# Attention tiles issued in groups of two: scores, a value run, then the transposes of both tiles

### What is the reference?

```python
# q, k, v: (2, 8, 768, 64); proj: (64, 6)
q_bits = (q @ proj > 0); k_bits = (k @ proj > 0)          # 6 hash bits for each row
mask = bucket(q_bits)[:, :, :, None] == bucket(k_bits)[:, :, None, :]
scores = where(mask, (q @ k.T) / sqrt(64), -1e9)
attn = exp(scores - max(scores)); attn /= attn.sum(-1) + 1e-9
x = (attn @ v) as (1536, 512)
logits = x @ w_gate                                       # 8 experts
expert, gate = argmax(logits), softmax(logits)[expert]
out = gate * (relu(x @ w1[expert]) @ w2[expert])          # w1: (8, 512, 1024), w2: (8, 1024, 512)
```

### What does the change do?

The twelve tiles of a pair go by twos. On TensorE both tiles' scores are issued back to back, then a value run, then the transposes of the tile two back and of the tile one back, with a preparation unit, the hash bits or a tail between the two transposes; of the two preparation units in a group the first now stands before the value run. VectorE takes both maxima first and then the copies and the low parts; ScalarE takes an exponential, a high part and a copy for each of the two tiles. The waits themselves are unchanged.

```diff
--- before.py
+++ after.py
@@ -493,16 +493,23 @@
                 act.activation(xT_half[half][:], pv_ps[:, 0:HALF], ACT.Copy).then_inc(s.xT_ready, 1)
 
             def pair(i, par, prev=True, prev_warm=True, warm=True, nxt=True):
-                for t in range(TILES):
+                for t in range(0, TILES, 2):
                     if prev and t in (2, 8):
                         xT_copy(i - 1, t // 8, prev_warm)
+                    exp(i, t, par, warm)
+                    if nxt and t < UNITS:
+                        prep_high(i + 1, t, prep_ps)
                     if t >= 2:
                         pT1_copy(i, t - 2, warm)
                     elif prev:
-                        pT1_copy(i - 1, TILES - 2 + t, prev_warm)
+                        pT1_copy(i - 1, TILES - 2, prev_warm)
+                    exp(i, t + 1, par, warm)
                     if nxt and t < UNITS:
-                        prep_high(i + 1, t, prep_ps)
-                    exp(i, t, par, warm)
+                        prep_high(i + 1, t + 1, prep_ps)
+                    if t >= 2:
+                        pT1_copy(i, t - 1, warm)
+                    elif prev:
+                        pT1_copy(i - 1, TILES - 1, prev_warm)
 
             def gate_exps(u):
                 act.wait_ge(s.exps_in, u + 1)
@@ -671,21 +678,28 @@
                               rowsum_eps[:]).then_inc(s.sums_ready, 1)
 
             def pair(i, par, prev=True, prev_warm=True, warm=True, nxt=True, route=None):
-                for t in range(TILES):
-                    if t in (2, 5) and route is not None:
-                        route(t // 3)
-                    if nxt and t == UNITS + 2:
-                        masks(i + 1)
-                    if prev and t in (TILES - 3, TILES - 1):
-                        tail(i - 1, t // (TILES - 1))
+                for t in range(0, TILES, 2):
+                    if t in (4, 8) and route is not None:
+                        route(t // 4 - 1)
                     maximum(i, t)
+                    maximum(i, t + 1)
                     if t >= 2:
                         pT0_copy(i, t - 2, warm)
                     elif prev:
-                        pT0_copy(i - 1, TILES - 2 + t, prev_warm)
+                        pT0_copy(i - 1, TILES - 2, prev_warm)
                     if nxt and t < UNITS:
                         prep_low(i + 1, t, prep_ps)
-                    if prev and t == UNITS:
+                    if prev and t in (TILES - 4, TILES - 2):
+                        tail(i - 1, t // (TILES - 2))
+                    if t >= 2:
+                        pT0_copy(i, t - 1, warm)
+                    elif prev:
+                        pT0_copy(i - 1, TILES - 1, prev_warm)
+                    if nxt and t < UNITS:
+                        prep_low(i + 1, t + 1, prep_ps)
+                    if nxt and t == UNITS + 0:
+                        masks(i + 1)
+                    if prev and t == 2:
                         sums(i - 1, 1 - par)
 
             def w1_low(e):
@@ -991,24 +1005,27 @@
                 last.then_inc(s.pos_ready, 1)
 
             def pair(i, par, prev=True, prev_warm=True, warm=True, nxt=True, tails=True, route=False):
-                for t in range(TILES):
-                    if route and t == 1:
+                for t in range(0, TILES, 2):
+                    if route and t == 2:
                         pe.wait_ge(s.tail_read, i * 2 - 2)
                         for u in range(2 * B - 2):
                             positions(u)
                     scores(i, t, par, warm)
-                    if prev and t == 1:
+                    scores(i, t + 1, par, warm)
+                    if nxt and t < UNITS:
+                        prep_unit(i + 1, t, 1 - par, tails)
+                    if prev and t == 0:
                         value_run(i - 1, 0, 2 * NR, 1 - par, prev_warm)
-                    if prev and t in (3, 5, 7):
-                        value_run(i - 1, 1, t - 3, 1 - par, prev_warm)
-                    if t in (9, 11):
-                        value_run(i, 0, t - 9, par, warm)
+                    if prev and t in (2, 4, 6):
+                        value_run(i - 1, 1, t - 2, 1 - par, prev_warm)
+                    if t in (8, 10):
+                        value_run(i, 0, t - 8, par, warm)
                     if t >= 2:
                         transpose_probs(i, t - 2, warm)
                     elif prev:
-                        transpose_probs(i - 1, TILES - 2 + t, prev_warm)
+                        transpose_probs(i - 1, TILES - 2, prev_warm)
                     if nxt and t < UNITS:
-                        prep_unit(i + 1, t, 1 - par, tails)
+                        prep_unit(i + 1, t + 1, 1 - par, tails)
                     if nxt and t == UNITS:
                         prep_unit(i + 1, UNITS, 1 - par, tails)
                         prep_unit(i + 1, UNITS + 1, 1 - par, tails)
@@ -1018,6 +1035,10 @@
                              [(s.tail_read, i * 2 - 2), (s.rows_ready, 2 * B - 2)])
                     if prev and t == TILES - 2:
                         tail(i - 1, 1, [(s.tail_read, i * 2 - 1)])
+                    if t >= 2:
+                        transpose_probs(i, t - 1, warm)
+                    elif prev:
+                        transpose_probs(i - 1, TILES - 1, prev_warm)
 
             pe.wait_ge(s.const_g, 4)
             warm_up(score_ps[0][:, 0, :], 2)
```

### What did one profiled run look like?

One profiled execution on the slowest core, in us unless ns is written; L12 is line 12 of the kernel. 1 busy time (PEld: TensorE's weight loads), 2 busy tenths in 40 slices (PEclk: granted clock), 3 DMA queues, 4 the chain that ended last, 5 costly groups with the idle time before them and its releaser, 6 DMA issues.

```text
span 485.3 us, 8775 instructions
## 1 busy us (share of the span) xinstructions
PE 458.8 (95%) x2988; PEld 353.1 (73%) x2989; DVE 337.0 (69%) x702; ACT 263.6 (54%) x553; POOL 40.3 (8%) x53
## 2 busy tenths in 40 slices
PE   5989999999999999999999679999999999999994
PEld 2566676676676776767676339898989898989893
DVE  4587777777777777787786547676767686858541
ACT  3476666566566576566565406464646463737330
POOL 7000000000000000000130230010101101010101
PEclk9999999999999999999999889999999999999998
DMA  7787377656875699537444144839392929384300
GB/s 137 174 169 164 65 155 229 145 135 187 186 218 119 155 317 232 180 62 157 160 155 150 56 173 164 287 136 319 107 348 85 358 87 337 113 318 128 121 1 29
DMA packets 58796, 82.74 MB, mean 170 GB/s; under 512 B 29399, under 2 KB 32527, under 8 KB 58768
## 3 DMA queue, kind: packets, MB, share of 16 engines
q1 hardware_dynamic: 54672, 75.67, 54.6%
q0 software_dynamic: 2240, 6.31, 3.4%
q10 hardware_dynamic: 1856, 0.40, 0.4%
HBM read 47.24 MB, written 16.81 MB: 132 GB/s over the span
## 4 chain that ended last, share of the span: by engine, by line
PE 85%; DVE 5%; DMA 3%; ACT 2%; issue 2%; SPq 1%; POOL 1%; ACTq 0%; POOLq 0%; DVEq 0%
PE score_ps L1077 19%; PE score_ps L1092 18%; PE pv_ps L953 14%; PE score_ps L925 13%; PE pT_ps L938 13%; PE prep_ps L884 2%; PE prep_ps L874 2%; ACT probs L473 2%; PE prep_ps L970 1%; PE pT_ps L1062 1%; PE prep_ps L971 1%; DVE one_negmax L649 1%; SPq L301 1%; DMA proj_in<-in_proj 1%; DMA slots<-dispatch 1%
## 5 line engine op out<-in xcount | busy, mean ns | idle before, releaser
L649 DVE TENSOR_REDUCE one_negmax<-score_ps 128x1 f32<-128x768 f32 x96 | 91.4, 952 | 21.6 <-PE score_ps L925 21.2
L473 ACT ACTIVATE probs<-score_ps,exp_coef 128x768 f32<-128x768 f32 x96 | 95.4, 994 | 8.9 <-DVE exp_coef L652 8.4
L485 ACT ACTIVATE probsT<-pT_ps 128x384 f32<-128x384 f32 x96 | 47.3, 493 | 82.4 <-PE pT_ps L938 82.2
L938 PEld LDWEIGHTS pT_ps<-ident,probs 128*128 128x128 f32 x576 | 64.5, 140 | 33.4 <-issue 24.4
L938 PE MATMUL pT_ps<-ident,probs 128*128 128x128 f32 x576 | 81.2, 277 | 3.4 <-DVE probsT L662 3.1
L953 PE MATMUL pv_ps<-probsT,v_in 128*64 128x384 f32 x384 | 72.5, 499 | 0.7 <-ACT xT_half L493 0.7
L662 DVE COPY probsT<-pT_ps 128x384 f32<-128x384 f32 x96 | 53.2, 554 | 26.3 <-PE pT_ps L938 26.2
L925 PE MATMUL score_ps<-hi_mask 128*128 128x384 f32 x192 | 57.8, 382 | 2.7 <-ACT probs L473 1.8
L566 ACT ACTIVATE w_hi<-w_raw 128x512 fp32r<-128x512 f32 x64 | 40.0, 625 | 35.1 <-PE score_ps L1092 35.1
L1092 PE MATMUL score_ps<-w_hi,h_hi 128*128 128x512 f32 x128 | 51.0, 399 | 0.0
L1092 PE MATMUL score_ps<-w_hi,h_lo 128*128 128x512 f32 x128 | 50.5, 394 | 0.0
(11 more groups left out here) (125 smaller groups left out, 593.8 us busy)
## 6 DMA issues: line engine op xcount, KB each, us to landing
w_raw<-in_moe_w SPq DMA_DIRECT2D x16, 2048.0 KB, 8.4
lo_hi<-split SPq DMA_DIRECT2D x30, 384.0 KB, 5.8
dispatch<-zero_row SPq DMA_DIRECT2D x6, 1028.0 KB, 6.0
hi_mask<-split SPq DMA_DIRECT2D x15, 384.0 KB, 6.8
slots<-dispatch SPq DMA_DIRECT2D x8, 514.0 KB, 3.7
q_in<-in_q SPq DMA_DIRECT2D x32, 96.0 KB, 2.9
v_in<-in_v SPq DMA_DIRECT2D x8, 384.0 KB, 3.3
out_moe<-zero_row SPq DMA_DIRECT2D x6, 512.0 KB, 6.4
```

What stands on the lines that cost most here:

```text
L473: act.activation(probs[:, t % NP, :].rearrange("p (a c) -> p a c", a=2), score_ps[t % 2][:, :, 0:HALF], ACT.Exp, bias=exp_coef[:, t, 1:2], ...
L485: act.activation(probsT[:, j // JH, h, JH:J, (j % JH) * P:(j % JH + 1) * P], pT_ps[1][:, 0:HALF].rearrange("p (a c) -> p a c", a=JH), ACT. ...
L649: ve.tensor_reduce(one_negmax[:, t, 1:2], score_ps[t % 2][:, :, 0:HALF], AX.XY, ALU.max, negate=True).then_inc(s.max_done, 1)
L938: last = pe.transpose(pT_ps[bank_n][:, a * P:(a + 1) * P], probs[:, t % NP, kt * P:(kt + 1) * P], ident[:])
```

### What were the times without the change?

| | before |
|---|---|
| median of 3 runs | 486.87 us (485.81 to 486.98) |
| profiled execution, own time | 487.02 us |
| span in its trace | 485.3 us |
| TensorE matmul (PE) busy | 458.8 us, 95% |
| TensorE weight load (PEld) busy | 353.1 us, 73% |
| VectorE (DVE) busy | 337.0 us, 69% |
| ScalarE (ACT) busy | 263.6 us, 54% |
| share of TensorE in the chain of work that ended last | 85% |

### What did the forecast say?

TensorE was taken to bound the attention stage; 13 to 14 us for preparation units plus 2 to 4 us for second transposes, with 2 us allowed for back-to-back scores, gave about +14 us: 501 us, range 494 to 506.

### Faster or slower?

Change in run time: +3.8%.

| | before | changed |
|---|---|---|
| median | 486.93 us (4 runs, 485.81 to 491.25) | 506.59 us (4 runs, 505.23 to 506.87) |
| profiled execution, own time | 487.02 us | 506.45 us |
| span in its trace | 485.3 us | 504.7 us |

The ratio is 1.0382, with a 95% interval of 1.0347 to 1.0416: the change makes the kernel slower by about 19 us.

The account below looks back on a forecast made before the run.

Parts of the forecast that it names:

- The wait of the second preparation unit: In each group's second preparation unit on TensorE: waits for VectorE's low part, about 1.1 us late, 13 times, 13 to 14 us.
- The second transpose right behind the first: Where nothing stands between a group's two transposes: second waits for the copy's end, 0.43 us, 11 times, counted 2 to 4 us.
- Scores back to back: Two tiles' scores issued together on TensorE: could save a change of operands, but measured paces show no gain; 2 us allowed.
- The late second exponential: Rival from the experiments, not the forecast: ScalarE's second exponential, now behind two maxima, holds up the scores; no chance given.

### Why was the prediction right, and where it was off?

The main cause is the one forecast. TensorE bounds the attention stage, and the new order makes it wait for VectorE. In a group of two tiles VectorE now computes the low part of the first preparation unit only after it has copied the transposes that stand directly ahead of the second unit on TensorE. The second unit therefore waits 0.79 to 0.89 us, twice in each of pairs 1 to 6; in all, preparation units waited 13.0 us, where they did not wait before. With nothing but the low part moved ahead of that copy the kernel took 499.99 us instead of 506.59 us (505.18 us in a second series). Some of this difference belongs to a start that varies between executions; in pairs 1 to 6, which lie behind it, the move gave back 5.2 of the 11.1 us by which the change had lengthened them. With the high part, too, ahead of the first exponential, and the low part between the two maxima, the kernel took 497.45 us, and 6.8 of the 11.1 us came back.

- **The wait of the second preparation unit (forecast: the unit starts 1.81 us after the transposes, about 1.1 us late, 13 times, 13 to 14 us).** The mechanism was right; that the sum was met, 13.0 us, is partly luck. In the pair in the middle the unit started 1.66 and 1.77 us after the transposes, which is 0.95 and 1.06 us later than before, and TensorE stood idle for 0.79 and 0.89 us of that. The forecast added whole durations, while VectorE's copy and low part start 0.48 us apart though each is recorded with 0.55 to 0.56 us. The twelve waits of pairs 1 to 6 come to 9.9 us, where twelve times 1.1 us are 13.2 us. The first pair made up for it: its two waits were 2.31 and 0.79 us, where the forecast had one of 1.1 us. There is no value run there to fill the time, and the high part waits behind the first exponential.
- **The second transpose right behind the first (forecast: 0.43 us, 11 times, 2 to 4 us net).** Transposes waited for copies 9.9 instead of 3.1 us, so 6.8 us more, above the forecast. There are 13 such groups and not 11, as the last two of the first pair belong to them. Most of their waits were 0.41 to 0.55 us, but one in the first pair was 1.94 us and one in the last 1.22 us. The term was too small because the copy stands not only behind the transposes but, in VectorE's list, behind both maxima and what comes ahead of these: at the wait of 1.94 us the transposes began at 37.37 us, but the copy at 39.43 us, behind two instructions for masks and both maxima. When the value run was put between the two transposes, so that the first began 1.5 us earlier, the wait in the fourth group was 0.70 us rather than 0.55 us.
- **Scores back to back (forecast: no gain, 2 us allowed).** In the pair in the middle a group's second scores start 0.78 to 0.81 us after its first, as one tile's scores took 0.78 us to the next work before. The groups with hash bits and tails, in which TensorE waits in neither kernel, took 16.23 us together instead of 16.33 us: the grouping itself gives 0.1 us in these three.
- **The time (forecast: 501 us, 494 to 506).** The median of 506.59 us is 0.6 us above that range, and 505.18 us in a second series is inside it. For pairs 1 to 6 the two waits of the forecast come to 15.8 us (twelve of 1.1 us, six of 0.43 us) before what it took off, and these pairs grew by 11.1 us. What the forecast did not have is the size of the first pair, which grew by 3.7 us where two waits of 1.1 and 0.43 us were counted, and a start that was 2.9 us longer in the first profile of the changed kernel and 1.7 us in the second.
- **The late second exponential** was no cause: no scores waited for an exponential in the changed kernel. ScalarE's largest idle time (78.6 us before exponentials, 8.9 us before the change) lies before the first exponential of each group and cost the scores no wait either. It is not without effect: the high part stands behind that exponential, and with the low part ahead of the copy it was the high part that the low part waited for.

The Trainium skill says in "TensorE: Matmul & The Clock Gate", section "Architectural detail", that ScalarE and VectorE take their instructions strictly first in, first out. The trace agrees: the low part's input was ready at 154.12 us, VectorE was idle until 154.34 us, and the low part still began only at 154.82 us, behind a copy whose own input came late.

### What carries over to other kernels?

When work on the bounding engine is regrouped, follow each buffer's way round through the other engines' lists: what a buffer's reader stands behind there decides when the buffer comes free, however idle that engine is on average. A single buffer that is refilled twice in a group needs its reader ahead of anything that waits for work between the two fills; moving that one entry gave back 5.2 of the 11.1 us that the change had cost in pairs 1 to 6. Where the start of a kernel varies between executions (here the first scores began between 17.7 and 20.6 us), compare stretches behind it as well as whole times. Idle time that jumps on an engine off the critical path (ScalarE's 78.6 us) is no evidence until a wait of the bounding engine points to it; look first which instructions it stands before, and where it stood before the change.

### What did the runs show of the hardware that was not expected?

TensorE ran slowly at the start in some executions. Hash bits ahead of the first scores, the same 16 instructions, in the timeline of the kernel before and of the changed one:

```profile
10.58 1.50 PE L884 MATMUL prep_ps<-split,proj_w 128*32 128x384 f32 x16 [1.82 <-DVE split L625]
...
17.72 0.91 PE L925 MATMUL score_ps<-hi_mask 128*128 128x384 f32 x2
```

```profile
11.55 2.79 PE L898 MATMUL prep_ps<-split,proj_w 128*32 128x384 f32 x16 [1.26 <-DVE split L632]
...
20.62 0.91 PE L939 MATMUL score_ps<-hi_mask 128*128 128x384 f32 x2
...
25.22 0.55 PE L888 MATMUL prep_ps<-ident,q_in 128*128 128x128 f32 x3 [2.31 <-DVE split L632]
25.52 0.72 PE L939 MATMUL score_ps<-hi_mask 128*128 128x384 f32 x2
```

They took 2.79 us instead of 1.50 us, nearly twice as long; in the second profile of the changed kernel, 2.76 us. There the windows view shows the granted clock of this stretch (third number from the right):

```profile
10.58:13.27 2.69, 2.69 (x16) 0.72 (x16) 1.88 (x6) 0.23 (x1) 0.52 (x1) 0.52 0.54 114
```

So the engine ran at the lower of its two levels (1.2 instead of 2.4 GHz); it had stood idle for 1.98 us right before. For the first of these profiles that is an inference from the durations: its trace has no record of the clock before 15.60 us, and the view prints 1.00 where there is none. Idle time alone does not settle it: the kernel before had idled 1.82 us ahead of its hash bits and ran them in 1.50 us. The Trainium skill says in "TensorE: Matmul & The Clock Gate", Part 1, that the number of slow matmuls at a kernel's start varies from run to run; the two profiles of the changed kernel agree, as six transposes ahead of the hash bits took 1.49 us in the first and 0.82 us in the second.

A second slow stretch followed the 2.31 us wait of the first pair, and there the record shows it: in the windows of the changed kernel's first profile the granted clock from 25 to 29 us is 0.60.

```profile
25.00:29.00 4.00, 3.78 (x16) 3.69 (x17) 2.65 (x5) 1.93 (x5) 0.00 (x0) 0.60 0.51 91
```

From 25.52 us on, the scores of two tiles took 2.43 us to the next work; those of the next group took 1.47 us. That wait was paid for twice, once as a wait and once in the matmuls behind it. The wait of 1.94 us that ended at 40.12 us had no such stretch behind it: the granted clock from 38 to 45 us is 1.00.
